# Second MLP: chunks of the hidden layer taken two at a time, wider token groups, low halves of the input kept in place

### What is the reference?

```python
def _moe2_ref(x, w_in, w_out):        # x 2304 x 512, w_in 512 x 2048, w_out 2048 x 512
    h = x @ w_in
    relu6 = np.clip(h + 3.0, 0.0, 6.0)
    g = h * relu6 / 6.0
    return (g @ w_out).astype(np.float32)
```

### What was edited?

The tokens are cut into five groups of 384, 512, 512, 512 and 384. TensorE computes the hidden values of two chunks in a row and then the outputs of the two chunks before them. In the first group, where projections stand between the chunks, two of them now follow each other. The low halves of the input are written over `xT` itself, and the room of `x2_lo` goes to the wider buffers. A group of four token tiles uses PSUM banks 4 to 7.

```diff
-GT = 3
+GROUP_TILES = (3, 4, 4, 4, 3)
+GROUP_AT = [sum(GROUP_TILES[:i]) * P for i in range(len(GROUP_TILES) + 1)]
+GT = max(GROUP_TILES)
 GW = GT * P
-NG = NT // GT
+NG = len(GROUP_TILES)
+RUN = 2
...
+        with nc.sbuf_tensor("xT_lo", [P, NC, TOK], F32R) as xT_lo:
+            pass
         xT = sb(ctx, "xT", [P, NC, TOK])
...
+        def x2_lo(g, c_):
+            return xT_lo[:, c_, group_tokens(g)]
...
-                ps = bank(f % 4, GW)
+                w = group_width(g)
+                ps = bank(f % 4, w)
                 for c_ in range(NC):
                     cols = slice(c_ * P, (c_ + 1) * P)
-                    xh, xl = x2_hi[g % 2][:, c_, :], x2_lo[g % 2][:, c_, :]
+                    xh, xl = x2_hi[g % 2][:, c_, 0:w], x2_lo(g, c_)
...
-                for k in range(GT):
+                    if g == 1:
+                        pe.wait_ge(x2_done, NPJ)
+                    wait(pe, out_copied_act, act_copies(g))
+                    wait(pe, out_copied_dve, dve_copies(g))
+                for k in range(GROUP_TILES[g]):
...
             for g in range(NG):
-                for f in range(NF2):
+                for f in range(0, NF2, RUN):
                     j = NF2 * g + f
-                    hidden2(j, g, f)
-                    if g == 0 and f == 1:
+                    for i in range(RUN):
+                        hidden2(j + i, g, f + i)
+                    if g == 0 and f == 0:
                         transpose_ln(NT - 1, 0)
                         transpose_ln(NT - 1, 1)
                     if g == 0 and 2 <= f < 2 + NC:
-                        project(NPJ - NC + f - 2, 0, 24)
-                    if f >= 2:
-                        output(j - 2, g, f - 2)
-                    elif g >= 1:
-                        output(j - 2, g - 1, NF2 + f - 2)
+                        for i in range(RUN):
+                            project(NPJ - NC + f + i - 2, 0, 24)
+                    for i in range(RUN):
+                        if f >= RUN:
+                            output(j + i - RUN, g, f + i - RUN)
+                        elif g >= 1:
+                            output(j + i - RUN, g - 1, NF2 + f + i - RUN)
             last_outputs()
```

More of the change, by code:

```diff
@@ L246, in units_before, with group_tokens, group_width, act_copies @@
     return PAIRS * (1 + max(phase_of(at), phase_of(at + P // 2 - 1), phase_of(at + P // 2), phase_of(at + P - 1)))
+def group_tokens(g):
+    return slice(GROUP_AT[g], GROUP_AT[g + 1])
+def group_width(g):
+    return GROUP_AT[g + 1] - GROUP_AT[g]
+def act_copies(g):
+    return sum((n + 1) // 2 for n in GROUP_TILES[:g])
+def dve_copies(g):
+    return sum(n // 2 for n in GROUP_TILES[:g])
 def columns_of(t):
@@ L384, in build @@
         x2_hi = [None, None]
-        x2_lo = [None, None]
         x2_hi[0] = sb(second, "x2_hi0", [P, NC, GW], F32R)
-        x2_lo[0] = sb(second, "x2_lo0", [P, NC, GW], F32R)
         act = [sb(second, f"act{p}", [P, GW]) for p in range(2)]
-        sb(second, "a_left", [P, A_WORDS - 2 * EARLY * WT - 2 * NC * GW - 2 * GW])
+        sb(second, "a_left", [P, A_WORDS - 2 * EARLY * WT - NC * GW - 2 * GW])
         for f in range(EARLY, NF2):
@@ L394, in build @@
         out_sb = sb(second, "out_sb", [P, GT, DM])
-        x2_lo[1] = sb(second, "x2_lo1", [P, NC, GW], F32R)
         x2_hi[1] = sb(second, "x2_hi1", [P, NC, GW], F32R)
@@ L718, in _, with out_rows @@
                 sp.dma_start(w2_raw[f][:, NC * P:WT], w2_out[:, f, :]).then_inc(w2_late_loaded[n % 2], 16)
-            out_g = out.rearrange("(g k p) d -> g p k d", p=P, k=GT)
+            def out_rows(g):
+                return out[group_tokens(g), :].rearrange("(k p) d -> p k d", p=P)
             for g in range(NG - 1):
[L721 to L730, removed]
+                sp.wait_ge(out_copied_act, act_copies(g + 1))
+                sp.wait_ge(out_copied_dve, dve_copies(g + 1))
+                sp.dma_start(out_rows(g), out_sb[:, 0:GROUP_TILES[g], :]).then_inc(out_stored, 16)
+            for k in range(GROUP_TILES[NG - 1]):
+                if k % 2 == 0:
+                    sp.wait_ge(last_copied_act, k // 2 + 1)
+                else:
+                    sp.wait_ge(last_copied_dve, k // 2 + 1)
+                sp.dma_start(out_rows(NG - 1)[:, k, :], out_sb[:, k, :]).then_inc(out_stored, 16)
+            sp.wait_ge(out_stored, 16 * (NG - 1 + GROUP_TILES[NG - 1]))
         @block.gpsimd
@@ L1066, in output @@
                         pe.wait_ge(x2_done, NPJ - NC)
-                    wait(pe, out_copied_act, 2 * g)
-                    wait(pe, out_copied_dve, g)
-                for k in range(GT):
+                    if g == 1:
[3 more added lines that the diff above has]
+                for k in range(GROUP_TILES[g]):
                     rows = slice(k * P, (k + 1) * P)
@@ L1292, in split_x2 @@
                 dve.wait_ge(x2_hi_done, NC * g + c_ + 1)
-                dve.tensor_tensor(x2_lo[g % 2][:, c_, :], xT[:, c_, GW * g:GW * (g + 1)],
-                                  x2_hi[g % 2][:, c_, :].bitcast(F32), ALU.subtract).then_inc(x2_lo_done, 1)
+                dve.tensor_tensor(x2_lo(g, c_), xT[:, c_, group_tokens(g)],
+                                  x2_hi[g % 2][:, c_, 0:group_width(g)].bitcast(F32), ALU.subtract).then_inc(x2_lo_done, 1)
             for n in range(-2, END + 1):
@@ L1337, in gate @@
             def gate(j, f):
+                w = group_width(j // NF2)
                 dve.wait_ge(relu2_done, j + 1)
-                dve.scalar_tensor_tensor(out=act[f % 2][:, :], in0=act[f % 2][:, :], scalar=6.0, in1=bank(f % 4, GW),
+                dve.scalar_tensor_tensor(out=act[f % 2][:, 0:w], in0=act[f % 2][:, 0:w], scalar=6.0, in1=bank(f % 4, w),
                                          op0=ALU.min, op1=ALU.mult).then_inc(gate_done, 1)
             def split_gate(j, f):
+                w = group_width(j // NF2)
                 dve.wait_ge(g_hi_done, j + 1)
-                dve.scalar_tensor_tensor(out=g_lo[f % 2][:, :], in0=act[f % 2][:, :], scalar=1.0 / 6.0,
-                                         in1=g_hi[f % 2][:, :].bitcast(F32), op0=ALU.mult,
+                dve.scalar_tensor_tensor(out=g_lo[f % 2][:, 0:w], in0=act[f % 2][:, 0:w], scalar=1.0 / 6.0,
+                                         in1=g_hi[f % 2][:, 0:w].bitcast(F32), op0=ALU.mult,
                                          op1=ALU.subtract).then_inc(g_lo_done, 1)
@@ L1350, in copy_out @@
                 wait(dve, out_stored, 16 * g)
-                dve.tensor_copy(out_sb[:, 1, :], bank(5)).then_inc(out_copied_dve, 1)
+                for k in range(1, GROUP_TILES[g], 2):
+                    dve.tensor_copy(out_sb[:, k, :], bank(4 + k)).then_inc(out_copied_dve, 1)
             for g in range(NG):
@@ L1369, in _ @@
             dve.wait_ge(out_stored, 16 * (NG - 1))
-            dve.wait_ge(out_last, 2)
-            dve.tensor_copy(out_sb[:, 1, :], bank(5)).then_inc(last_copied_dve, 1)
+            for k in range(1, GROUP_TILES[NG - 1], 2):
+                dve.wait_ge(out_last, k + 1)
+                dve.tensor_copy(out_sb[:, k, :], bank(4 + k)).then_inc(last_copied_dve, 1)
         @block.scalar
@@ L1457, in split_x2 @@
                 if c_ == 0:
-                    sc.wait_ge(x2_done, NC * pairs_before(range(GT * g, GT * (g + 1))))
+                    sc.wait_ge(x2_done, NC * pairs_before(range(GROUP_AT[g] // P, GROUP_AT[g + 1] // P)))
                     wait(sc, h2_ready, NF2 * (g - 1))
@@ L1462, in split_x2 @@
                         sc.wait_ge(scale_ready, UNITS)
-                sc.activation(x2_hi[g % 2][:, c_, :], xT[:, c_, GW * g:GW * (g + 1)], ACT.Copy).then_inc(x2_hi_done, 1)
+                sc.activation(x2_hi[g % 2][:, c_, 0:group_width(g)], xT[:, c_, group_tokens(g)], ACT.Copy).then_inc(x2_hi_done, 1)
             sc.wait_ge(consts_done, 4)
@@ L1498, in relu_shift @@
                 wait(sc, g_lo_done, j - 1)
-                sc.activation(act[f % 2][:, :], bank(f % 4, GW), ACT.Relu, bias=three[:, 0:1]).then_inc(relu2_done, 1)
+                w = group_width(j // NF2)
+                sc.activation(act[f % 2][:, 0:w], bank(f % 4, w), ACT.Relu, bias=three[:, 0:1]).then_inc(relu2_done, 1)
             def copy_gate(j, f):
@@ L1503, in copy_gate @@
                 wait(sc, out_done, j - 1)
-                sc.activation(g_hi[f % 2][:, :], act[f % 2][:, :], ACT.Copy, scale=1.0 / 6.0).then_inc(g_hi_done, 1)
+                w = group_width(j // NF2)
+                sc.activation(g_hi[f % 2][:, 0:w], act[f % 2][:, 0:w], ACT.Copy, scale=1.0 / 6.0).then_inc(g_hi_done, 1)
             def copy_out(g):
@@ L1508, in copy_out @@
                 wait(sc, out_stored, 16 * g)
-                for k in (0, 2):
+                for k in range(0, GROUP_TILES[g], 2):
                     sc.activation(out_sb[:, k, :], bank(4 + k), ACT.Copy).then_inc(out_copied_act, 1)
@@ L1533, in _ @@
             sc.wait_ge(out_stored, 16 * (NG - 1))
[L1534 to L1537, removed]
```

(3 more changed lines are left out.)

### What does the profiler show before the change?

The page is one execution under the profiler, slowest core; times in us unless marked ns, Lnnn a source line. Parts: engine busy times, 40 slices in busy tenths (PEclk is TensorE's granted clock), DMA queues, the critical chain, the costliest instruction groups (busy, mean ns, idle before and its releaser), DMA issues.

```text
span 841.7 us, 13645 instructions
## 1 busy us (share of the span) xinstructions
PE 814.5 (97%) x4834; PEld 737.3 (88%) x4834; DVE 425.8 (51%) x1034; ACT 396.0 (47%) x873; POOL 289.9 (34%) x414
## 2 busy tenths in 40 slices
PE   9987999999999999999999999999999999999998
PEld 8866898889889989888899999999999999999996
DVE  7777778777677787765542322222322222222222
ACT  5776777666766776653332523222322222222222
POOL 3655578665565776622853510000000000000000
PEclk9998999999999999999999999999999999999999
DMA  8643445443433534404022101001000001000000
GB/s 285 223 128 102 142 135 162 117 143 116 130 111 103 138 115 132 114 1 150 30 72 87 64 0 38 1 1 39 1 1 37 1 1 38 1 1 27 11 1 38
DMA packets 39858, 63.95 MB, mean 76 GB/s; under 512 B 4656, under 2 KB 22064, under 8 KB 39792
## 3 DMA queue, kind: packets, MB, share of 16 engines
q1 hardware_dynamic: 39792, 63.08, 23.7%
HBM read 58.27 MB, written 4.79 MB: 75 GB/s over the span
## 4 chain that ended last, share of the span: by engine, by line
PE 89%; DVE 4%; ACT 4%; issue 2%; POOL 0%; DVEq 0%; POOLq 0%; ACTq 0%
PE psum L1033 11%; PE psum L993 11%; PE psum L1057 8%; PE psum L1055 8%; PE psum L1056 8%; PE psum L1073 8%; PE psum L1074 8%; PE psum L1072 8%; PE psum L960 6%; PE psum L927 5%; PE psum L910 2%; PE psum L911 2%; PE psum L1012 2%; ACT prob L1387 2%; PE psum L956 1%
## 5 line engine op out<-in xcount | busy, mean ns | idle before, releaser
L1339 DVE SCALAR_TENSOR_TENSOR act<-act,psum 128x384 f32<-128x384 f32 x96 | 53.2, 554 | 283.6 <-ACT act L1499 283.6
L1499 ACT ACTIVATE act<-psum,three 128x384 f32<-128x384 f32 x96 | 55.9, 582 | 284.1 <-PE psum L1057 284.1
L1057 PE MATMUL psum<-x_hi,w_lo 128*128 128x384 f32 x384 | 129.5, 337 | 0.0
L1055 PE MATMUL psum<-x_hi,w_hi 128*128 128x384 f32 x384 | 129.4, 337 | 0.0
L1056 PE MATMUL psum<-x_lo,w_hi 128*128 128x384 f32 x384 | 129.0, 336 | 0.0
L1074 PE MATMUL psum<-w_hi,g_lo 128*128 128x512 f32 x282 | 111.5, 396 | 0.0
L1073 PE MATMUL psum<-w_lo,g_hi 128*128 128x512 f32 x282 | 111.4, 395 | 0.0
L1072 PE MATMUL psum<-w_hi,g_hi 128*128 128x512 f32 x282 | 109.7, 389 | 0.0
L1409 ACT ACTIVATE p_hi<-psum 128x384 fp32r<-128x384 f32 (+1 forms) x112 | 54.7, 503 | 83.1 <-PE psum L927 51.3
L1387 ACT ACTIVATE prob<-prob,nmax 128x128 f32<-128x128 f32 (+4 forms) x144 | 83.4, 580 | 18.9 <-DVE nmax L1183 18.0
L1201 DVE TENSOR_TENSOR p_lo<-psum,p_hi 128x384 fp32r<-128x384 f32 (+1 forms) x112 | 62.8, 573 | 47.1 <-ACT p_hi L1409 46.5
(11 more groups left out here) (119 smaller groups left out, 1813.3 us busy)
## 6 DMA issues: line engine op xcount, KB each, us to landing
qk_raw<-qk SPq DMA_DIRECT2D x32, 480.0 KB, 3.4
bias<-cum_dram SPq DMA_DIRECT2D x80, 128.0 KB, 3.5
v_raw<-v_rows SPq DMA_DIRECT2D x32, 160.0 KB, 2.3
bias_tail<-cum_dram SPq DMA_DIRECT2D x32, 144.0 KB, 4.0
qk_raw<-qk SPq DMA_DIRECT2D x16, 256.0 KB, 2.6
w_raw<-w_in SPq DMA_DIRECT2D x16, 256.0 KB, 3.3
w_raw<-w_out SPq DMA_DIRECT2D x16, 256.0 KB, 4.1
out<-out_sb SPq DMA_DIRECT2D x5, 768.0 KB, 3.6
```

What stands on the lines that cost most here:

```text
L1055: pe.matmul(ps, w2_hi[f][:, cols], xh, start=(c_ == 0), stop=False)
L1057: last = pe.matmul(ps, w2_lo[f][:, cols], xh, start=False, stop=(c_ == NC - 1))
L1499: sc.activation(act[f % 2][:, :], bank(f % 4, GW), ACT.Relu, bias=three[:, 0:1]).then_inc(relu2_done, 1)
```

### How fast was the old version?

| What | Before |
|---|---|
| time, median of 3 runs (us) | 844.77 (844.63 to 846.26) |
| time of the profiled execution (us) | 843.93 |
| span of the profiled execution (us) | 841.7 |
| TensorE busy | 814.5 us, 97% of the span |
| VectorE busy | 425.8 us, 51% |
| ScalarE busy | 396.0 us, 47% |
| GpSimd busy | 289.9 us, 34% |
| `hidden2` matmuls (128x384) | 1152, mean 336 to 337 ns each |
| `output` matmuls (128x512), all but the last two chunks | 846, mean 389 to 396 ns each |
| chain that ended last | TensorE 89%, VectorE 4%, ScalarE 4% |

### What was expected?

TensorE's matmul stream was taken to bound the second MLP. 844.77 - 0.8 (hidden matmuls) + 1.5 (uncovered copies) = 845.5 us, less a little for a short wait: 845.2 us, range 843.2 to 847.0.

### What happened to the run time?

New time over old: 0.9951, so close to no change.

The changed kernel takes 840.57 us, the median of 6 runs (840.33 to 841.38), against 844.7 us for the kernel before (6 runs, 844.08 to 846.26). The ratio is 0.9951 with a 95% interval of 0.9941 to 0.9961: it is faster by 0.5%, or 4.1 us. The time lies outside the predicted range of 843.2 to 847.0 us.

The account below looks back on a forecast made before the run.

Parts of the forecast that it names:

- The output work stays at 864 matmuls of 512 columns: Second MLP's output matmuls on TensorE: number and width stay as before, so no time change was counted for them.
- the fixed part of a hidden matmul: Second MLP: 64 chunk visits of 384 columns become 48 of 512, 134.4 to 133.0 us; 0.8 of 1.4 us counted.
- the cost of the two uncovered copies: First group: second and fourth last projections wait for the shared PSUM bank's copy, 0.7 to 0.8 us each, 1.5 us added.
- The short wait before the first projection: First group: the second hidden chunk covers this wait, taking a little off the sum, from 845.5 to 845.2 us.
- no waits in the stage that two chunks in a row could hide: Second MLP: TensorE has no waits between chunks for the new order to remove, so no gain was counted there.
- the 0.6 us wait in the last chunk: Last chunk of the second MLP: TensorE's only wait, behind hidden values, gate and split, stays in the new order.
- The way to the other side: Second MLP: 576 input-reading matmuls of 512 columns start 5 ns farther apart, 2.9 us more, 848.1 us; slower had chance 0.18.

### Why was the prediction wrong?

It forecast 845.2 us, within 0.2% of before; measured were 840.57 us against 844.7 us.

**The main cause.** The changed kernel is faster because its output matmuls, the same 864 with the same 512 columns, start nearer each other: 227.6 ns in place of 231.2 ns, which makes their runs 2.9 us shorter. The span fell by 3.1 us; the hidden matmuls gave another 1.8 us, and the projections took 1.6 us back. In the kernel before, a turn from hidden to output matmuls was followed by nine late starts (231 ns apart on average), and its runs of output matmuls were nine long; so the steady distance of 226.7 ns was reached only in the four runs that stood behind projections of the first MLP and in the last outputs. Two parts of the change act on that. With two chunks in a row as the only edit, the nine late starts stayed and nine at 227 ns followed: outputs 198.4 us in place of 200.3, 1.9 us less. With the low halves of the hidden matmuls' input written over `xT` as the only edit, the late stretch fell from nine matmuls to six: 198.7 us, 1.6 us less. Both together, still in groups of 384 tokens, gave 197.6 us, 2.7 us less; the wider groups added 0.2 us. Why a turn is followed by late starts at all stays open.

**The sum, step by step.** The time of the second MLP's stream in the traces, in us, from the kernel before to the changed one, with the parts added in two orders:

| Step | Outputs | Hidden | Projections | Together |
|---|---|---|---|---|
| low halves in place | -1.62 | -0.14 | 0.00 | -1.76 |
| then pairs | -1.10 | -0.92 | +1.58 | -0.43 |
| then wider groups | -0.23 | -0.70 | +0.01 | -0.92 |
| or, after the first step, wider groups | +0.42 | -1.46 | -0.01 | -1.05 |
| then pairs | -1.74 | -0.16 | +1.60 | -0.30 |

Either way the sum is -3.11 us. The shares of pairs and of wider groups depend on the order, as the parts act on the same stretches.

**The step that failed: "The output work stays at 864 matmuls of 512 columns".** With it the prediction put the change of the output matmuls at nothing. The number stayed, and the price was taken to stay with it. The 231 ns that the trace of the kernel before shows between two such starts are the mean of nine late starts, not the price of a matmul. This term was missing from the sum, and it is -2.9 us. The trace of the kernel before held the lower distance in two places, at the very end and behind the projections. There the nine outputs of a chunk begin at 433.57 us; these are the sixth of them and the hidden matmul behind the last:

```profile
434.73 0.39 PE L1074 MATMUL psum<-w_hi,g_lo 128*128 128x512 f32 x1
...
435.64 0.33 PE L1055 MATMUL psum<-x_hi,w_hi 128*128 128x384 f32 x1
```

The first five distances are 232 ns on average, and the last four 227 ns.

**The term that was mis-sized: the fixed part of a hidden matmul.** The prediction expected 0.8 us from wider hidden matmuls, 1152 becoming 960, and hidden matmuls took 1.8 us less. It compared the steady distance at 384 columns (173 ns) with the late one at 512 (231 ns) and found the same price for a column. Steady against steady, the kernel with two chunks in a row as the only edit has 173.3 ns at 384 columns (hidden matmuls) and 226.7 at 512 (output matmuls), which is 53.4 ns for 128 columns and leaves about 13 ns for each matmul whatever its width; by that estimate 192 matmuls fewer save 2.5 us. The Trainium skill, "TensorE: Matmul & The Clock Gate", section "Back-to-back issue gap", gives N/2.4 + 2.5 ns for an isolated gap, about 216 ns at 512 columns. These runs agree with its slope of 1/2.4 ns for a column, and not with its constant: here, with a weight load before each matmul, it is 13 ns. Not all of the 2.5 us came, since hidden matmuls of 512 columns stayed at 231.6 ns, near the late distance; no run shows one at a steady 226.7 ns. Of the 1.8 us that came, wider groups gave 0.7 us where chunks already went in pairs, and 1.5 us where they went one at a time. Pairs, in which a second chunk follows without a turn, gave the hidden matmuls 0.9 us in groups of 384 tokens and 0.2 us in the wider groups; the prediction's sum had nothing for that.

**Right: the cost of the two uncovered copies.** In the first group two projections of the first MLP now follow each other, twice, and the second of each pair waits until VectorE has emptied the one PSUM bank that they share. Each pair was to lose 0.7 to 0.8 us, 1.5 us in all. Measured are 1.2 us of waits, and 13.9 us for transposes and projections where it was 12.4. With the outputs of a chunk put back between the two projections of a pair, that time fell by 1.7 us, and the kernel took 839.16 us, 1.4 us less than the changed kernel. The short wait before the first projection, 0.3 us between two starts in the kernel before (430.31 to 430.61 us), went as well, as the prediction said.

**Right, but not enough:** TensorE had no waits in the stage that two chunks in a row could hide, and the 0.6 us wait in the last chunk stayed. A stage busy without waits was read as one with nothing to gain but the fixed part of fewer matmuls, while its distances still held 4.5 ns on each of 864 matmuls, 3.9 us.

**The way to the other side** was that matmuls of 512 columns that read the input start 5 ns farther apart than the outputs, for 2.9 us more. They do start 4 ns farther apart, 231.6 ns against 227.6. But it is the outputs that came down; against the 231 ns that the prediction had counted for hidden matmuls, 231.6 ns cost 0.3 us on 576 of them.

**The sizes together.** The prediction had the kernel 0.4 us slower, and the stream of the second MLP came out 3.1 us shorter. Of the 3.5 us between them, the output matmuls are 2.9 and the hidden ones 1.0, and the projections cost 0.4 us more than the 1.2 us counted for them in all. The median fell by 1.0 us more than the span; that part stands outside the span and in the spread of the runs, and no step of the prediction speaks of it.

### What carries over to other kernels?

A TensorE that is busy without a break and never waits can still hold time. Read the distances between starts one by one, by their position behind each change of kind, and take the smallest steady one as the price before sizing anything by a mean. It may stand in one corner of the trace only, as here behind the projections. Where two kinds of matmuls alternate in short runs, longer runs are worth trying, and any chain that stood covered between two short runs (here a PSUM bank's copy) has to stay covered. A change of a buffer's place is not neutral until a run has shown it (here it was worth 1.6 us on matmuls that don't read that buffer), so count it as a part of its own.

### What did the runs show of the hardware?

Behind a turn from hidden to output matmuls the first starts are late, in a pattern that repeats itself within 1 ns. In the kernel before, and with two chunks in a row as the only edit, the distances are 229, 233, 236, 224, 231, 236, 228, 232 and 231 ns, and then 227 ns where the run goes on. With the low halves in place, in groups of 384 tokens, they are 224, 231, 236, 228, 232 and 231 ns, the last six of the same row, and then 227; in groups of 512, one chunk at a time, eight are late. Behind projections, in the kernel before, only about the last five of it are left.

It is not ScalarE or VectorE at work beside TensorE. In the changed kernel, in a group of 512 tokens, the first 12 hidden matmuls of a pair start 224 to 241 ns apart with both engines idle, and the last 12 outputs ahead of them (550.57 to 553.29 us) 227 ns apart with both at work for most of that time:

```profile
550.83 0.63 ACT L1545 ACTIVATE g_hi<-act 128x512 fp32r<-128x512 f32 x1 [2.11 <-PE psum L1106]
...
552.11 0.69 DVE L1328 TENSOR_TENSOR xT_lo<-xT,x_hi 128x512 fp32r<-128x512 f32 x1
...
556.27 0.69 ACT L1539 ACTIVATE act<-psum,three 128x512 f32<-128x512 f32 x1 [4.28 <-PE psum L1087]
```

It is not the waits ahead of the hidden matmuls: without them, in all groups but the first, hidden matmuls of 512 columns are 231.63 ns apart, against 231.64. It is not the number of turns alone: in a kernel with twice as many, outputs were 228.4 ns apart where nothing waited, against 229.9 with half as many turns. The stretch is shorter where the low halves of the hidden matmuls' input lie in `xT`, six late starts against nine in groups of 384 tokens, with every other buffer in its old place, although output matmuls don't read the low halves. What makes the stretch, and why hidden matmuls of 512 columns stay at 231.6 ns through a whole run of 24, stays open.
